# g's remainder (g_lo) and two of the hidden blocks are placed 128 bytes further on in SBUF

## The diff under test

One constant is added to one offset. `g_lo` and `block_sb6` and `block_sb7` move together by 128 bytes in every partition; all instructions, their order and their waits stay. With the kernel's base of 1152 bytes, `g_lo` goes from byte 198144 (a multiple of 512) to 198272 (128 above one). `g_hi` lies at 103552, `wo2_hi` at 87168 and `wo2_lo` at 27776, each 128 above a multiple of 512.

```diff
     out_sb = [at(f"out_sb{i}", [P, DM], F32, r0 + 4 * DT * CT + 4 * DM * i) for i in range(ACCS)]
-    upper_at = r0 + 4 * DT * CT + 4 * DM * ACCS
+    upper_at = r0 + 4 * DT * CT + 4 * DM * ACCS + 128
     g_hi = at("g_hi", [P, SLOTS, CT], F32R, lower_at)
     g_lo = at("g_lo", [P, SLOTS, CT], F32R, upper_at)
     blk_at = [ysize + 4 * W * i for i in range(3)] + [lower_at + gsize]
     blk_at += [raw1_at + 2 * wsize + 4 * W * i for i in range(2)] + [upper_at + gsize + 4 * W * i for i in range(2)]
```

## The computation

```python
def _moe2_ref(x, w_in, w_out, s, b):      # x: 4608 x 512, w_in: 512 x 2048, w_out: 2048 x 512
    h = x @ w_in
    r = np.maximum(h, 0.0)
    g = s * (r * r) + b
    return (g @ w_out).astype(np.float32)
```

## Baseline

| what | value |
|---|---|
| median of 3 runs | 1470.54 us (1469.84 to 1472.61) |
| the profiled execution | 1467.44 us |
| its span in the trace | 1465.6 us |
| mean granted TensorE clock | 0.981 |
| PE busy | 1415.4 us, 97% of the span |
| PEld (weight load) busy | 1315.1 us, 90% |
| DVE busy | 953.5 us, 65% |
| ACT busy | 731.5 us, 50% |
| chain that ended last | PE 84%, of it L798 24% and L876 to L878 27% |

### One profiled run, no edit

The page is one execution under the profiler, slowest core; times in us unless marked ns, Lnnn a source line. Parts: engine busy times, 40 slices in busy tenths (PEclk is TensorE's granted clock), DMA queues, the critical chain, the costliest instruction groups (busy, mean ns, idle before and its releaser), DMA issues.

```text
span 1465.6 us, 23932 instructions
## 1 busy us (share of the span) xinstructions
PE 1415.4 (97%) x8684; PEld 1315.1 (90%) x8684; DVE 953.5 (65%) x1532; ACT 731.5 (50%) x1306; POOL 83.4 (6%) x64
## 2 busy tenths in 40 slices
PE   6778999999999999999999999999999999999999
PEld 4778999899999999899889899898989989899897
DVE  3857677676767768977865383644779466484752
ACT  4545555556555535555655363553656335263450
POOL 3420000000000032311000000000000000000000
PEclk8789999999999999999999999999999999999999
DMA  8421322232232043544401112010231311213111
GB/s 216 108 65 58 90 82 83 67 106 86 78 90 82 34 141 107 206 173 159 172 30 58 47 54 72 25 61 36 90 135 70 109 65 64 88 48 122 50 36 65
DMA packets 124831, 129.20 MB, mean 88 GB/s; under 512 B 52032, under 2 KB 88896, under 8 KB 124736
## 3 DMA queue, kind: packets, MB, share of 16 engines
q1 hardware_dynamic: 121536, 126.77, 26.6%
q10 hardware_dynamic: 3200, 1.18, 0.3%
HBM read 85.46 MB, written 42.47 MB: 87 GB/s over the span
## 4 chain that ended last, share of the span: by engine, by line
PE 84%; DVE 3%; issue 1%; ACT 1%; DMA 1%; DVEq 0%; ACTq 0%
PE pair L590 29%; PE pair L798 24%; PE pair L878 9%; PE pair L877 9%; PE pair L876 9%; PE pair L582 1%; PE pair L625 1%; PE pair L620 1%; DVE h_lo L1492 1%; PE pair L653 1%; DMA h_raw<-h_scratch 1%; PE pair L622 0%; DVE y_lo L1569 0%; DVE x_new L1386 0%; ACT first_rinv L965 0%
## 5 line engine op out<-in xcount | busy, mean ns | idle before, releaser
L590 PE MATMUL pair<-x_hi,w_hi 128*128 128x288 f32 x1008 | 308.4, 306 | 27.4 <-DVE c L1434 11.2
L590 PE MATMUL pair<-x_lo,w_hi 128*128 128x288 f32 x1008 | 301.4, 299 | 0.0
L590 PE MATMUL pair<-x_hi,w_lo 128*128 128x288 f32 x1008 | 300.3, 298 | 0.0
L798 PE MATMUL pair<-y_hi,win_hi 128*128 128x384 f32 x672 | 226.7, 337 | 3.5 <-DVE y_sb L1722 2.8
L878 PE MATMUL pair<-wo_hi,g_lo 128*128 128x512 f32 x576 | 228.8, 397 | 0.0
L877 PE MATMUL pair<-wo_lo,g_hi 128*128 128x512 f32 x576 | 227.9, 396 | 0.0
L798 PE MATMUL pair<-y_hi,win_lo 128*128 128x384 f32 x672 | 226.4, 337 | 0.0
L798 PE MATMUL pair<-y_lo,win_hi 128*128 128x384 f32 x672 | 226.3, 337 | 0.0
L590 PEld LDWEIGHTS pair<-x_hi,w_hi 128*128 128x128 f32 x1008 | 193.0, 192 | 36.0 <-DVE c L1434 13.6
L876 PE MATMUL pair<-wo_hi,g_hi 128*128 128x512 f32 x576 | 224.3, 389 | 0.0
L590 PEld LDWEIGHTS pair<-x_lo,w_hi 128*128 128x128 f32 x1008 | 193.4, 192 | 0.3 <-issue 0.3
(11 more groups left out here) (151 smaller groups left out, 2092.4 us busy)
## 6 DMA issues: line engine op xcount, KB each, us to landing
y_raw<-y_scratch SPq DMA_DIRECT2D x12, 1536.0 KB, 6.7
h_scratch<-h_sb SPq DMA_DIRECT2D x24, 576.0 KB, 3.7
h_raw<-h_scratch SPq DMA_DIRECT2D x6, 2304.0 KB, 8.7
y_scratch<-y_sb SPq DMA_DIRECT2D x12, 768.0 KB, 3.8
part_scratch<-out_sb SPq DMA_DIRECT2D x36, 256.0 KB, 2.0
out_sb<-part_scratch SPq DMA_DIRECT2D x36, 256.0 KB, 2.7
out_dram<-out_sb SPq DMA_DIRECT2D x36, 256.0 KB, 2.0
q_in<-in_q_dram SPq DMA_DIRECT2D x60, 144.0 KB, 2.6
```

The source lines that it names most:

```text
L590: mm = nc.tensor.matmul(bank, w[:, kt, :], m[:, kt, :], start=start and kt == 0 and n == 0, stop=kt == kts - 1 and n == 2, skip_group_chec ...
L798: mm = nc.tensor.matmul(bank, wt[i][:, w, kt, :], mt[:, m, kt, :], start=start and kt == 0 and n == 0, stop=stop and kt == KH - 1 and n == ...
```

## On the chip

Run time went down by 0.55%.

| | kernel before | kernel after |
|---|---|---|
| median of 6 runs | 1471.43 us (1469.84 to 1472.98) | 1463.85 us (1461.62 to 1464.24) |
| ratio after to before, 95% interval | | 0.9945 [0.9933, 0.9958] |
| profiled execution, its span | 1467.44 us, 1465.6 us | 1464.24 us, 1462.4 us |
| mean granted TensorE clock | 0.981 | 0.984 |
| first L798 matmul to last L878 matmul in the trace | 756.5 us | 750.8 us |

The last two lines of the table are worked out from the starts of all matmuls in the two traces; after the first, which is longer, the iterations of a trace agree to 0.001 us. The two profiled executions differ by only 3.2 us, because the one of after reached the second MLP 2.5 us later (707.9 against 705.4 us), in code that the change doesn't touch.

A forecast was written before the change was run, and what follows sets the result against it. The prediction took TensorE to bound the kernel in the second MLP; with no instruction, byte or wait changed, its sum was 576 times 0, so no change: 1470 us, between 1465.5 and 1474.5 us 8 times in 10.

The forecast's parts named there:

- TensorE bounds the kernel there: Second MLP: TensorE busy for a whole 100 us stretch at full clock, VectorE 56 us and ScalarE 44 us of it.
- 576 times 0: Output product: 576 weight loads of g_lo, each costing its streaming matmul nothing extra, so no change in time.
- the 0.2% beyond which the forecast counted a change: Whole kernel: chances of faster by over 0.2% 0.20, within 0.2% 0.63, slower by over 0.2% 0.17.
- The other side, 10 ns each: Output product: g_lo's new place shifts 576 matmuls by 10 ns, 5.8 us; chance slower 0.17, faster 0.20.

The follow-up runs named there:

- the first three kernels: Against the kernel before: g_lo alone moved 128 bytes, ratio 0.9965; the two hidden blocks alone moved 128, 0.9995; g_hi alone moved 384, 1.0016.

## Afterwards

### Why the prediction was wrong

The main cause, in one sentence: in the output product the weights `g_lo` lay 128 bytes off the place, within 512 bytes, of the streamed operands `wo2_hi` and `wo2_lo`, and for that, after two of every three matmuls the next one started 5 to 7 ns later than after the third; the move made the places agree, an iteration fell from 62.58 to 62.09 us, and the output product got 5.7 us shorter in the traces, out of the 7.6 us between the two medians.

- *TensorE bounds the kernel there, and VectorE's work on the moved buffers would land in idle time.* Right. TensorE is busy for whole stretches in both traces, VectorE's writes of `g_lo` take 607 to 620 ns in both, and with the two hidden blocks moved alone the kernel took 1469.64 us against 1469.89 us.
- *Only TensorE's reading of `g_lo` can reach the end.* Right: with `g_lo` alone moved the iteration was 62.09 us, that of the full change.
- *The load of 0.19 us hides under a matmul of 0.23 us, with 40 ns to spare.* True of the load, and no answer to the question. The load itself takes a median of 188 ns before and after. What changed is the time from one matmul's start to the next, although the load had room.
- *The matmul that streams while `g_lo` is loaded starts the next no later than the others; so the sum is 576 times 0.* This is the step that failed. It was read from a timeline in hundredths of a us, where all three spacings are 0.23. In ns their means were 227, 232 and 234. The page's own group lines had it too, with mean durations of 389, 396 and 397 ns for three matmuls of the same shape. Over 576 groups of three matmuls a difference of 10 ns a group is 5.8 us, twice the 0.2% beyond which the forecast counted a change: a row must be read at the resolution that its count multiplies it to.
- *The other side, 10 ns each, is as conceivable faster (1465 us) as slower (1476 us).* The size came out near, in part by luck: the 10 ns were one step of a rounded display, put on one matmul of three, and the runs show some 5 and 6 ns on two of them, 11 ns a group. The direction was left open, though the same rows hinted at it: both matmuls shown at 0.40 us, where the third has 0.39, were those next to `g_lo`, the one operand out of line with the others, and the move put it in line.
- That it is the relation of the two operands, and not a bad address, is shown by four runs. `g_lo` at its old place ran at a mean of 227 ns a matmul once `g_hi` and `wo2` lay there as well (1463.63 us against 1470.13 us). `wo2` moved 128 bytes off weights that agreed with each other gave a mean of 233 ns at each of the three matmuls (1473.27 us, where the kernel before took 1469.89 us). `g_hi` moved to agree with `g_lo`, but not with `wo2`, gave a mean of 232 ns at each (1471.66 us). And `g_lo` off by 128 bytes the other way gave 232 and 234 ns as before (1469.72 us).
- The Trainium skill, on its page "SBUF — State Buffer", section "Who interferes with whom", gives TensorE two independent read ports, one for the moving operand and one for LDWEIGHTS, and says "PE and ACT never wait on anyone." So far as that is meant of these two reads of one engine too, the traces here don't agree: with the same instructions in the same order, the matmul's spacing went from 227 to 233 ns by the place of one operand against the other.

Open points. The timed difference is 7.6 us (0.9945, from 6.2 to 9.9 us), the second MLP's share by the traces 5.7 us; the rest of at least 0.5 us isn't accounted for. Later runs of the kernel before had medians of 1469.89 us (28 runs) and 1470.13 us (19 runs); against these the change's 1463.85 us is 6.0 to 6.3 us less, so the rest may be no more than scatter. The start of the second MLP lies between 704.3 and 708.3 us in the eight traces, though none of them changes what comes ahead of it, so single executions scatter by more than the rest; moving `g_lo` alone gave a ratio of 0.9965, placing all four operands at multiples of 512 one of 0.9953. How the place acts, and why the matmul after the mismatched load is also late (234 ns, though it loads and streams operands that agree), no run here tells. The cost doesn't grow in proportion to the mismatched loads: by the means a group of three matmuls took 681 to 683 ns with none off, 694 ns with one load in three off, and 697 to 699 ns with all three off. In this product only differences of 0 and of 128 bytes either way were tried, so whether 256 bytes would cost isn't known.

### What to carry to other kernels

Where TensorE is the bound, give the weights and the streamed operand of a matmul buffers that start at the same place within 512 bytes; here a difference of 128 bytes cost 5 to 7 ns of some 230 at each 512-column matmul that it touched, and a constant in an offset won about 0.4% of the kernel by the traces and 0.55% by the timed runs. Try it rather than take it for granted: matmuls of 288 columns in the same kernel showed no such cost. To find such a cost, compare matmuls of one shape by their mean ns, not in rounded us: a line that is some ns above its siblings at a count of hundreds is worth a look at its operands' addresses. Move one operand at a time, and check the theory with everything moved together, since here the first theory (a bad address) fitted the first three kernels and fell at the fourth, where only the streamed operand was moved.

### What the runs showed of the hardware

- The second MLP's other product shows what looks like the same cost, unasked for; that it is the same isn't shown, since `win0` was never moved. Of its four sets of weights one, `win0`, lies at a multiple of 512, the other three and the streamed `y` lie 128 above one. The matmuls with `win0` start 176.4 ns apart on average in the trace before and 177.2 ns after, those with the other three 173.7 and 173.9 ns, again without the gaps over 300 ns. Once settled, the steps with `win0` go 174, 175, 182, 176, 173 ns and round again, while the others keep to 173 or 174. That moving `win0` would gain 504 times 2.7 ns = 1.4 us is an estimate from these means; it wasn't tried.
- The undisturbed step fits one form at the granted clock of 1.00, 2.4 GHz, at three lengths of stream: the median is 133 ns for 288 columns, 173 for 384 and 227 for 512, which is columns / 2.4 plus 13 ns, within 1 ns. What lies above it is excess that can be looked for.
- It takes a while to settle. After a switch from 384 to 512 columns, the first nine or so steps of the output product go from 224 to 236 ns in the kernel after too, and then stay at 226 and 227.
- One thing speaks against a simple rule: the first MLP's matmuls of 288 columns stream from all four places within 512 bytes that are multiples of 128, with weights always at 128, and in both traces the median spacing is 133 ns at each of the four. The cost showed at 384 and 512 columns alone.
